# Gram products issued from alternating row halves into two banks, and POOL's small work at other places of the slot

## The edit

Three things. GA0 and GA1, and GA2 and GA3, become neighbours in the order of steps, and TensorE computes both at the place of the first: the products of rows 0 to 63 and of rows 64 to 127 are issued in turn into two banks, and the second step does nothing on TensorE. ScalarE's high part of the previous Gram goes ahead of a step's own copy. And the streams are placed anew: POOL's power of the key length at 0.20 of the slot (was 0.40), the reciprocal and the normalized keys at 0.41 and 0.45 (were 0.60 and 0.80), the query's parts in a stream of their own at 0.61 and 0.83, and the state's high and low parts at the norm's steps (were at xT, 0.83).

```diff
+FIRST_AHEAD, SECOND_AHEAD = 3, 2
+STEP_ORDER = [(3, "KT"), (2, "P4"), (3, "GA0"), (3, "GA1"), (2, "T4"),
+              (2, "Z4"), (2, "P5"), (3, "GA2"), (3, "GA3"), (2, "T5"),
+              (3, "P1a"), (2, "Z5"), (3, "P1b"), (2, "P6"), (3, "P2"),
+              (2, "T6"), (3, "T2"), (2, "Z6"), (3, "Z2"), (2, "P7"),
+              (3, "P3"), (2, "Z7a"), (3, "T3"), (2, "Z7b"), (3, "Z3")]
 def inversion_order(v, units):
-    first = [(step, Unit(v.c + 3)) for step in INV_FIRST] if 0 <= v.c + 3 < units else []
-    second = [(step, Unit(v.c + 2)) for step in INV_SECOND] if 0 <= v.c + 2 < units else []
-    both = [((i + 0.5) / len(part), n, x) for n, part in enumerate((first, second)) for i, x in enumerate(part)]
-    return [x for _, _, x in sorted(both, key=lambda e: e[:2])]
+    return [(step, Unit(v.c + ahead)) for ahead, step in STEP_ORDER if 0 <= v.c + ahead < units]
...
-  ... "prep": (4, PREP, 0.1, 0.9)}
+  ... "prep": (4, PREP[:2], 0.08, 0.24),
+           "keys": (4, PREP[2:], 0.39, 0.47), "query": (4, QUERY, 0.5, 0.94)}
...
         # POOL: q_lo moves from prep "kn" to query "q_lo"; S_lo from xT to norm "xn"
         # ACT: q_raw's scaling and kq_hi move from prep "inv" to query "q_hi"; S_hi from xT to norm "pow"
...
             def inv(step, u):                      # ACT
-                copies(step, u)
                 n = imm(u, step) - 1
                 if n > 0:
                     high_of(Unit(IMM_STEP[n][0]), IMM_STEP[n][1])
+                copies(step, u)
...
                 elif level == 0:                   # PE, GA steps
-                    i, j = int(step[2]), int(step[2]) % 2
+                    i = int(step[2])
+                    if i % 2:
+                        return
+                    n = imm(u, f"GA{i + 1}") - len(X)
+                    if n > 0:
+                        out.append((Unit(IMM_STEP[n][0]), IMM_STEP[n][1]))
                     wait_inv_out(pe, (u, "KT"), *out)
...
-                    rows = slice(j * DP, (j + 1) * DP)
+                    banks = (dst, xbank(u, f"GA{i + 1}"))
                     for m in range(2):
-                        pair = i // 2 * 2 + m
+                        pair = i + m
                         for n, (w, x) in enumerate(((kq_hi, kq_hi), (kq_hi, kq_lo), (kq_lo, kq_hi))):
-                            mm = nc.tensor.matmul(dst[:, 2 * P * m:2 * P * (m + 1)], w[rows, u.tri, pair, 0, :],
-                                                  x[rows, u.tri, pair, :, :]..., start=(n == 0), stop=(n == 2))
+                            for j in range(2):
+                                rows = slice(j * DP, (j + 1) * DP)
+                                mm = nc.tensor.matmul(banks[j][:, 2 * P * m:2 * P * (m + 1)], w[rows, u.tri, pair, 0, :],
+                                                      x[rows, u.tri, pair, :, :]..., start=(n == 0), stop=(n == 2))
+                                if m == 1 and n == 2:
+                                    mm.then_inc(s_imm, 1)
+                    if u.c < 3:
+                        for _ in range(KEEP_WARM):
+                            nc.tensor.matmul(psO[:, :], ident16, ...)
+                    return
```

More of the change, by code:

```diff
@@ L106 @@
 PREP = ["sum", "eps", "inv", "kn"]
+QUERY = ["q_hi", "q_lo"]
 CHAIN = ["KS", "U1", "NU", "TR", "KU", "Y"]
@@ L117, in in_act @@
     return step == "KT" or step[0] in "TZ" or step in ("P6", "P7")
+FIRST_AHEAD, SECOND_AHEAD = 3, 2
+STEP_ORDER = [(FIRST_AHEAD, "KT"), (SECOND_AHEAD, "P4"), (FIRST_AHEAD, "GA0"), (FIRST_AHEAD, "GA1"), (SECOND_AHEAD, "T4"),
+              (SECOND_AHEAD, "Z4"), (SECOND_AHEAD, "P5"), (FIRST_AHEAD, "GA2"), (FIRST_AHEAD, "GA3"), (SECOND_AHEAD, "T5"),
+              (FIRST_AHEAD, "P1a"), (SECOND_AHEAD, "Z5"), (FIRST_AHEAD, "P1b"), (SECOND_AHEAD, "P6"), (FIRST_AHEAD, "P2"),
+              (SECOND_AHEAD, "T6"), (FIRST_AHEAD, "T2"), (SECOND_AHEAD, "Z6"), (FIRST_AHEAD, "Z2"), (SECOND_AHEAD, "P7"),
+              (FIRST_AHEAD, "P3"), (SECOND_AHEAD, "Z7a"), (FIRST_AHEAD, "T3"), (SECOND_AHEAD, "Z7b"), (FIRST_AHEAD, "Z3")]
+assert sorted(step for _, step in STEP_ORDER) == sorted(INV)
 def inversion_order(v, units):
-    first = [(step, Unit(v.c + 3)) for step in INV_FIRST] if 0 <= v.c + 3 < units else []
-    second = [(step, Unit(v.c + 2)) for step in INV_SECOND] if 0 <= v.c + 2 < units else []
-    both = [((i + 0.5) / len(part), n, x) for n, part in enumerate((first, second)) for i, x in enumerate(part)]
-    return [x for _, _, x in sorted(both, key=lambda e: e[:2])]
+    return [(step, Unit(v.c + ahead)) for ahead, step in STEP_ORDER if 0 <= v.c + ahead < units]
 def mlp_order(v, units):
@@ L139 @@
 STREAMS = {"x2": (-1, ["X2"], 0.45, 0.51), "mlp": (0, None, 0.0, 1.0), "chain": (1, CHAIN, 0.0, 0.5),
-           "norm": (1, NORM, 0.44, 0.8), "xT": (1, ["xT"], 0.78, 0.88), "inv": (2, None, 0.0, 1.0), "prep": (4, PREP, 0.1, 0.9)}
+           "norm": (1, NORM, 0.44, 0.8), "xT": (1, ["xT"], 0.78, 0.88), "inv": (2, None, 0.0, 1.0), "prep": (4, PREP[:2], 0.08, 0.24),
+           "keys": (4, PREP[2:], 0.39, 0.47), "query": (4, QUERY, 0.5, 0.94)}
 AHEAD = 4
@@ L605, in prep, with query @@
                     nc.gpsimd.tensor_tensor(small[:, 1, :], small[:, 0, :], powers[:, 0, :], ALU.pow).then_inc(s_len, 1)
-                elif step == "kn":
+            def query(step, u):
+                if step == "q_lo":
                     pool.wait_ge(s_qhi, u.count(1, 1))
@@ L650, in norm @@
                     nc.gpsimd.tensor_tensor(small_m[:, 2:3], small_m[:, 1:2], powers[:, 1, 0:1], ALU.pow).then_inc(s_rms, 1)
-            def xT(step, u):
-                pool.wait_ge(s_Shi, u.count(1, 1))
-                nc.gpsimd.tensor_tensor(S_lo[:, :, :], St[:, :, :], S_hi[:, :, :], ALU.subtract).then_inc(s_Slo, 1)
+                elif step == "xn":
+                    pool.wait_ge(s_Shi, u.count(1, 1))
+                    nc.gpsimd.tensor_tensor(S_lo[:, :, :], St[:, :, :], S_hi[:, :, :], ALU.subtract).then_inc(s_Slo, 1)
             def nothing(step, u):
@@ L661, in _ @@
             pool.wait_ge(s_causal, 1)
-            phase1_slots({"prep": prep, "inv": inv, "chain": nothing, "norm": norm, "xT": xT, "mlp": nothing, "x2": nothing,
+            phase1_slots({"prep": prep, "inv": inv, "chain": nothing, "norm": norm, "xT": nothing, "query": query, "keys": prep, "mlp": nothing, "x2": nothing,
                           "weights": nothing, "weights2": nothing}, POOL_LEAD, lambda: None)
@@ L736, in prep, with query @@
                     nc.scalar.activation(k_sq[:, :, :], k_raw[:, u.par, :, :], ACT.Square).then_inc(s_psq, 1)
-                elif step == "inv":
+            def query(step, u):
+                if step == "q_hi":
                     loaded(act, s_q, u, q_loads)
@@ L751, in norm @@
                     nc.scalar.activation(xn[:, :], psC[:, 0:DM], ACT.Square, accum_out=small_m[:, 0:1]).then_inc(s_ysq, 1)
+                elif step == "pow":
+                    act.wait_ge(s_cd, cd(u, "S"))
+                    if u.back(1).exists():
+                        act.wait_ge(s_Slo, u.count(1, 0))
+                    nc.scalar.copy(S_hi[:, :, :], St[:, :, :]).then_inc(s_Shi, 1)
                 elif step == "xn":
@@ L757, in xT @@
             def xT(step, u):
[L758 to L761, removed]
                 act.wait_ge(s_xTm, u.count(1, 1))
@@ L823, in _ @@
             act.wait_ge(s_causal, 1)
-            phase1_slots({"prep": prep, "inv": inv, "chain": chain, "norm": norm, "xT": xT, "mlp": mlp, "x2": x2_out,
+            phase1_slots({"prep": prep, "keys": prep, "query": query, "inv": inv, "chain": chain, "norm": norm, "xT": xT, "mlp": mlp, "x2": x2_out,
                                "weights": weights, "weights2": weights2}, ACT_LEAD, first_x)
@@ L865, in _, with query @@
         def _(dve):
+            def query(step, u):
+                pass
             def prep(step, u):
@@ L1071, in prep @@
                 pass
+            query = prep
             def norm(step, u):
@@ L1093, in inv @@
                         pe.wait_ge(s_qlo, u.count(1, 1))
-                    rows = slice(j * DP, (j + 1) * DP)
+                    banks = (dst, xbank(u, f"GA{i + 1}"))
                     for m in range(2):
-                        pair = i // 2 * 2 + m
+                        pair = i + m
                         for n, (w, x) in enumerate(((kq_hi, kq_hi), (kq_hi, kq_lo), (kq_lo, kq_hi))):
-                            mm = nc.tensor.matmul(dst[:, 2 * P * m:2 * P * (m + 1)], w[rows, u.tri, pair, 0, :],
-                                                  x[rows, u.tri, pair, :, :].rearrange("p w t -> p (w t)"), start=(n == 0), stop=(n == 2))
+                            for j in range(2):
+                                rows = slice(j * DP, (j + 1) * DP)
+                                mm = nc.tensor.matmul(banks[j][:, 2 * P * m:2 * P * (m + 1)], w[rows, u.tri, pair, 0, :],
```

(7 more changed lines are left out.)

## What the kernel has to compute

```python
k_n = k / (norm(k) + 1e-6)
for t in range(S):                       # state: 48 x 48 for each head
    y[t] = q[t] @ state
    v_old = state.T @ k_n[t]
    state = state + beta[t] * outer(k_n[t], v[t] - v_old)
x = y as 3072 tokens x 384
xn = x / sqrt(mean(x * x) + 1e-6) * rms_g
x2 = (silu(xn @ w_gate) * (xn @ w_val)) @ w_out      # 384 -> 1536 -> 384
h = x2 @ w_in                                        # 384 -> 2048
out = (h * tanh(softplus(h))) @ w_out2               # 2048 -> 384
```

## The kernel as it stood

| what | value |
|---|---|
| median of 3 runs | 1241.99 us (1241.41 to 1244.19) |
| profiled execution: its own time / its span | 1244.32 us / 1242.5 us |
| PE busy | 1167.4 us, 94% |
| DVE / ACT / POOL busy | 635.2 us, 51% / 628.6 us, 51% / 459.0 us, 37% |
| mean granted clock | 0.988 |

### Profiler output for the unedited kernel

The page is one execution under the profiler, slowest core; times in us unless marked ns, Lnnn a source line. Parts: engine busy times, 40 slices in busy tenths (PEclk is TensorE's granted clock), DMA queues, the critical chain, the costliest instruction groups (busy, mean ns, idle before and its releaser), DMA issues.

```text
span 1242.5 us, 36464 instructions
## 1 busy us (share of the span) xinstructions
PE 1167.4 (94%) x15975; PEld 1027.9 (83%) x15975; DVE 635.2 (51%) x1045; ACT 628.6 (51%) x1217; POOL 459.0 (37%) x316
## 2 busy tenths in 40 slices
PE   3667999999999999999999999999999999999998
PEld 1345899999999999999999999998888888888886
DVE  5787666666666666666666665353212121212111
ACT  4455666666666666666666666445232323232322
POOL 2656665555666666666666664000000000000000
PEclk9987999999999999999999999999999999999999
DMA  4221011111111111111111100052000101010000
GB/s 126 90 80 37 15 28 28 28 28 28 28 28 29 28 28 28 28 28 28 29 28 29 28 16 16 15 186 83 21 31 1 51 1 51 1 52 1 11 16 26
DMA packets 40332, 44.47 MB, mean 36 GB/s; under 512 B 6000, under 2 KB 34288, under 8 KB 39792
## 3 DMA queue, kind: packets, MB, share of 16 engines
q1 hardware_dynamic: 40176, 42.15, 11.3%
HBM read 32.70 MB, written 9.44 MB: 34 GB/s over the span
## 4 chain that ended last, share of the span: by engine, by line
PE 72%; POOL 13%; DVE 7%; ACT 4%; issue 4%; DMA 0%; SPq 0%; ACTq 0%; DVEq 0%; POOLq 0%
PE bank L1215 16%; PE bank L1253 16%; PE bank L1268 16%; PE bank L1228 7%; POOL Noff L627 6%; PE bank L1098 6%; POOL Tt L643 4%; DVE small L880 3%; POOL small L605 3%; PE bank L1129 2%; PE bank L1156 1%; ACT NA_hi L680 1%; PE bank L1115 1%; DVE bank L984 1%; PE bank L1131 1%
## 5 line engine op out<-in xcount | busy, mean ns | idle before, releaser
L627 POOL TENSOR_TENSOR Noff<-NA_hi,const 128x512 f16<-128x512 f16 (+1 forms) x144 | 267.6, 1873 | 300.4 <-ACT NA_hi L680 300.2
L1041 DVE TENSOR_TENSOR g_lo<-gg,g_hi 128x512 fp32r<-128x512 f32 x96 | 66.5, 693 | 281.2 <-ACT gg L837 281.1
L834 ACT ACTIVATE g_hi<-bank 128x512 fp32r<-128x512 f32 x96 | 57.4, 598 | 259.8 <-PE bank L1253 259.8
L1215 PE MATMUL bank<-xT_hi,wg_hi 128*128 128x128 f16 x864 | 161.0, 220 | 0.7 <-DVE xT_lo L972 0.7
L1215 PE MATMUL bank<-xT_lo,wg_hi 128*128 128x128 f16 x864 | 160.8, 220 | 0.0
L1215 PE MATMUL bank<-xT_hi,wg_lo 128*128 128x128 f16 x864 | 160.7, 220 | 0.0
L1228 PE MATMUL bank<-hid_hi,wo_hi 128*128 128x128 f16 x864 | 158.6, 220 | 1.2 <-DVE hid_lo L989 1.2
L1215 PE MATMUL bank<-xT_hi,wv_hi 128*128 128x128 f16 x864 | 157.5, 220 | 2.2 <-DVE hid_lo L989 2.2
L1228 PE MATMUL bank<-hid_lo,wo_hi 128*128 128x128 f16 x864 | 158.1, 219 | 0.0
L1228 PE MATMUL bank<-hid_hi,wo_lo 128*128 128x128 f16 x864 | 158.0, 219 | 0.0
L1215 PE MATMUL bank<-xT_lo,wv_hi 128*128 128x128 f16 x864 | 157.2, 220 | 0.0
(11 more groups left out here) (149 smaller groups left out, 3321.6 us busy)
## 6 DMA issues: line engine op xcount, KB each, us to landing
stage<-w_out SPq DMA_DIRECT2D x7, 768.0 KB, 4.6
k_raw<-k_tok SPq DMA_DIRECT2D x24, 192.0 KB, 2.4
q_raw<-q_col SPq DMA_DIRECT2D x48, 96.0 KB, 2.6
v_raw<-v_tok SPq DMA_DIRECT2D x24, 192.0 KB, 2.8
x_col<-x2T SPq DMA_DIRECT2D x24, 192.0 KB, 2.1
xt_lo<-x_col SPq DMA_DIRECT2D x6, 768.0 KB, 4.9
out_col<-ot SPq DMA_DIRECT2D x6, 768.0 KB, 3.5
stage<-w_in SPq DMA_DIRECT2D x3, 1024.0 KB, 5.0
```

Of the source, the lines that this page charges most:

```text
L627: nc.gpsimd.tensor_tensor(Noff[:, u.par, level % 2, hs, :], NA_hi[:, u.tri, hs, 0, :], mask, ALU.mult).then_inc(s_pm, 1)
L834: nc.scalar.activation(g_hi[:, x.f % 4, :], HB[x.f % 4][:, :], ACT.Mish).then_inc(s_ghi, 1)
L1041: nc.vector.tensor_tensor(g_lo[:, x.f % 4, :], gg[:, x.f % 2, :], g_hi[:, x.f % 4, :].bitcast(F32), ALU.subtract).then_inc(s_glo, 1)
L1215: mm = nc.tensor.matmul(out[:, m * P:(m + 1) * P], w[:, k, f * P:(f + 1) * P], x[:, u.par, k, :], start=(k == 0 and i == 0), stop=(k == KT ...
```

## On the chip

The kernel now needs 3.6% less time.

| | before | after |
|---|---|---|
| median | 1241.7 us (1239.62 to 1244.19, 4 runs) | 1197.22 us (1195.65 to 1198.08, 4 runs) |
| profiled execution: time / span | 1244.32 / 1242.5 us | 1198.08 / 1196.3 us |
| ratio after / before | | 0.964, 95% interval 0.9619 to 0.966 |

The change made the kernel 44.5 us faster, 3.6%.

A forecast was written before the change was run, and what follows sets the result against it. TensorE's own issue time was taken to bound the kernel from 140 to 800 us. Merged Gram products save 36 us and imperfect overlap takes back 4: 1242 - 36 + 4 = 1210 us, range 1202 to 1228.

The forecast's parts named there:

- TensorE is busy 640 of 660 us, so its own issue time sets the pace; the Gram products are the only work shortened: TensorE, 140 to 800 us: its issue time sets the pace, and the change shortens only the Gram products there.
- A merged pair takes 0.85 us instead of 1.71; 42 pairs give 36 us: TensorE's Gram pairs: overlapping halves and one entry and exit save 0.85 us per pair, 36 us over 21 units.
- Without overlap of the halves 1234 us: TensorE's Gram pairs: if halves do not overlap, only saved edges remain, 8 us, giving 1234 us; chance about 0.1.
- Each change of half may cost an edge of 0.09 us, 1280 us: TensorE's Gram pairs: eleven edges make each of 48 pairs 0.8 us longer, about 1280 us; slower given chance 0.08.
- ScalarE's high part ahead of T4's copy makes P5 wait; 4 us taken back: ScalarE: second Gram's high part, delayed by VectorE's four scalings, delays T4's copy that P5 wants; 4 us added as estimate.
- The wait that was feared: TensorE at P5: waiting for ScalarE's copy of T4, behind the delayed high part; part of the 4 us taken back.
- The moved powers, key lengths and state parts sit on engines with slack and I give them nothing: Moved small work: engines have slack, POOL busy 381 of 660 us, so it was given no effect on the time.
- the large term: TensorE's merged Gram pairs: 42 x 0.85 = 36 us saved.
- the term for the new order: ScalarE's high part ahead of T4's copy, with both Grams reaching VectorE together: 4 us added to the time.
- the term for the moved work: Moved powers, key lengths and state parts on engines with slack: booked at nothing.

The follow-up runs named there:

- the Gram part alone: Kernel before with new order of steps, merged alternating Gram products and ScalarE's high part first, small work at its old places: 1178.87 us, ratio 0.9501.

## Looking back

### Why the time fell by 44.5 us, and where the prediction went wrong

The main cause is on TensorE. Its Gram products use half of the rows each. Issued in two separate steps, a pair cost 1.71 us; with lower and upper rows side by side in two banks it costs 0.85 us. With the new order of steps but every Gram step by itself the kernel took 1216.3 us; with the pairs merged as well 1178.9 us. By the two ratios to before (0.979 and 0.950) that is 36 us.

The other two terms pull against each other. The new order with ScalarE's high part first was worth 26 us by itself (1242.0 to 1216.3 us), as it took away two waits of TensorE of 0.5 us in every slot, which cost 0.66 us each; how much of it the order of steps gives and how much the order on ScalarE was not tried. The moved small work, added to that, gave back 18 us (1178.9 against 1197.2 us). 36 + 26 - 18 = 44 us. These sizes hold in this order: the small work moved in the kernel before, with nothing else, cost 36 us (1239.9 to 1275.6 us), about 21 us of it as the granted clock fell in 13 slots; in the changed kernel the granted clock is 1.00 in all 19 steady slots.

Point by point:

- "TensorE is busy 640 of 660 us, so its own issue time sets the pace; the Gram products are the only work shortened": right for the Gram products, but not the whole: the 20 us of idle time were passed over. They were not scattered remains: the list of waits has them as two lines with 19 waits each, 9.9 and 9.7 us. With the Gram part alone, without the moved small work, TensorE was busy 537.20 of 537.20 us.
- "A merged pair takes 0.85 us instead of 1.71; 42 pairs give 36 us": right. The trace after has 0.91 us from neighbour to neighbour, less 0.055 us; merging took 31.3 us out of 19 steady slots with 38 pairs (568.5 to 537.2 us). The Trainium skill, TensorEngine Tiling (Array Packing), Key Properties, says that row tiles load weights and multiply in parallel; this trace agrees, with two matmuls recorded in the 0.28 us of one.
- "Without overlap of the halves 1234 us": did not occur, and it was harder to provoke than thought. With the halves issued one after the other in a merged pair the kernel still took 1202.0 us, as the second half started 0.24 us after the first.
- "Each change of half may cost an edge of 0.09 us, 1280 us": did not occur; the products in turn keep a pitch of 0.11 us for two.
- "ScalarE's high part ahead of T4's copy makes P5 wait; 4 us taken back": this is the step that put the time below the range. The term had the wrong sign. The new order with the high part first, booked at +4 us, measured -26 us by itself: POOL started its series of multiplications 1.9 us after the last Gram product instead of 3.3 us, and the two waits of TensorE that hung on the series went. The wait that was feared hardly came: in the changed kernel the products on TensorE's line for P2 to P7 waited for a ScalarE copy once, for 2.2 us. A wait of 0.98 us in each slot did come, ahead of P2 and for a copy on VectorE, but from the moved keys.
- "The moved powers, key lengths and state parts sit on engines with slack and I give them nothing": this step failed too, in the other direction. A busy share of 58% on POOL says nothing about where in the slot it is busy. The reciprocal and the normalized keys at 0.41 and 0.45 of the slot fell on POOL's row of multiplications, from 413.87 to 421.59 us with one gap of 0.14 us, and were held until one of them ended; VectorE's copy for P2 stood behind. With these two alone put back to 0.60 and 0.80 the kernel took 1171.9 us, 25 us less than the whole change. The other moved parts are worth about 7 us in the other direction, mostly in the start-up. Booked at nothing, the moved work measured +18 us.

So the forecast of 1210 us had the large term right and was 13 us too high: 30 us too high in the term for the new order (+4 against -26), and 18 us too low in the term for the moved work (0 against +18). That it came as near as 13 us is luck, as the second error took back more than half of the first; without the moved work the time was 1178.9 us, 31 us below the forecast. The idle time of TensorE, 19.1 us in 19 slots before and 18.7 us after, hides both from anyone who compares totals.

What holds VectorE up is seen in the traces: the normalized keys take 557 ns where POOL is idle and, in slots where it multiplies, 1.76 us in the changed kernel and 2.38 us with the keys moved to 0.50 and 0.53 of the slot. In both they end 0.4 us after POOL's operation does (419.19 and 419.60; 390.23 and 390.64). VectorE's operations that read a PSUM bank as one input are not held: Tm took 0.68 us beside POOL's multiplications. The Trainium skill, SBUF — State Buffer, Who interferes with whom, says that a VectorE instruction with two SBUF inputs contends with a GpSimd instruction that reads SBUF. The keys have two such inputs, and this trace agrees. The same section calls the port pair that the two engines share an exclusive lock; the 2.38 us beside a multiplication of 2.12 us agree. Two SBUF inputs are not needed to be held: the scaling of the key lengths, which has one, took 2.09 us in the kernel before beside a multiplication of 2.13 us, and 0.18 us at its shortest.

### What to carry to other kernels

Products that use half of TensorE's rows belong next to each other in TensorE's own order, with nothing between them, one half into each of two banks: issued back to back a pair took 1.00 us instead of 1.5 us here, and in strict turn 0.76 us. When the bounding engine has a few per cent of idle time, read its list of waits before calling it full: a wait that occurs once in every slot is worth a little more than its length times the slots (0.66 us for 0.5 us here), and a change of order can remove it. Before a small VectorE operation is moved, look at what POOL does at the new place and at what stands behind it on VectorE; moving it by one step can only move the wait: with the reciprocal and the normalized keys at 0.50 and 0.53 of the slot instead of 0.41 and 0.45 the kernel took 1197.4 us, as long as the whole change, with the wait one product later.

### What the runs showed of the hardware

With twelve products issued as six for the lower and then six for the upper rows, the trace has the first of the second half at 404.44 us, 0.01 us after the third of the first half and, by the pitch of 0.11 us, 0.10 us before its fourth: read so, products on different halves did not start strictly in the order of issue.

One small VectorE operation on 8 numbers a partition (the scaling of the key lengths, in the kernel before) took 0.18 us at its shortest and 2.09 us with POOL's multiplication of 2.13 us beside it, twelve times as long. It stood in the chain to one of the two waits of each slot.

With only the small work moved, TensorE's granted clock went to 0.50 (1.2 GHz) for about 3 us behind a standstill of 1.85 us in 13 of 19 slots, and such a slot took 1.6 us more (34.0 against 32.4 us) than one with the same standstill and the clock at 1.00. Where the clock fell, the wait cost nearly twice its length.
